# Low parts moved to VectorE, the close ahead of the row tiles, and an exact end of the search, in a routed two-layer kernel

**Trace summary.** One profiled execution on the slowest core, in us unless ns is written; L12 is line 12 of the kernel. 1 busy time (PEld: TensorE's weight loads), 2 busy tenths in 40 slices (PEclk: granted clock), 3 DMA queues, 4 the chain that ended last, 5 costly groups with the idle time before them and its releaser, 6 DMA issues. The chain is left out here.

```text
span 831.6 us, 16598 instructions
## 1 busy us (share of the span) xinstructions
PE 723.4 (87%) x4919; PEld 634.1 (76%) x4919; DVE 525.3 (63%) x1600; ACT 292.2 (35%) x743; POOL 400.9 (48%) x549
## 2 busy tenths in 40 slices
PE   0899999996549698897988899998899999999996
PEld 0799999994227684766857688786789899899996
DVE  5799999985657574856667544356456456464652
ACT  4322222220024250422415255462345255254440
POOL 6788888882025641542725475646043223340441
PEclk9999999996659899897999999999999999999999
DMA  8977766723351332332303334355572515633610
GB/s 270 228 190 189 189 189 189 189 84 117 98 164 60 109 106 64 101 93 76 106 11 122 119 86 158 92 170 181 163 235 78 156 55 154 211 100 115 197 34 19
DMA packets 99638, 109.55 MB, mean 132 GB/s; under 512 B 39053, under 2 KB 83726, under 8 KB 99568
## 3 DMA queue, kind: packets, MB, share of 16 engines
q1 hardware_dynamic: 88384, 84.27, 35.8%
q0 software_dynamic: 4080, 12.61, 4.7%
q10 hardware_dynamic: 7104, 11.80, 4.3%
HBM read 89.45 MB, written 20.02 MB: 132 GB/s over the span
## 5 line engine op out<-in xcount | busy, mean ns | idle before, releaser
L535 POOL TENSOR_TENSOR parts_w2l<-all_w,parts_w2h 128x320 fp32r<-128x320 f32 x128 | 110.2, 893 | 111.0 <-ACT parts_w2h L522 110.3
L609 DVE SCALAR_TENSOR_TENSOR l_hl<-bank,l_hh 128x384 fp32r<-128x384 f32 (+1 forms) x138 | 78.2, 567 | 95.1 <-ACT l_hh L605 88.4
L605 ACT ACTIVATE l_hh<-bank 128x384 fp32r<-128x384 f32 (+1 forms) x138 | 68.8, 498 | 120.5 <-PE bank L576 106.0
L529 POOL TENSOR_TENSOR parts_w1l<-all_w,parts_w1h 128x384 fp32r<-128x384 f32 x64 | 63.2, 1011 | 91.8 <-ACT parts_w1h L515 78.3
L572 PE MATMUL bank<-l_xh,parts_w1h 128*128 128x384 f32 x256 | 90.9, 355 | 5.1 <-DVE l_xh L565 3.5
L573 PE MATMUL bank<-l_xl,parts_w1h 128*128 128x384 f32 x256 | 86.7, 339 | 0.0
L574 PE MATMUL bank<-l_xh,parts_w1l 128*128 128x384 f32 x256 | 86.6, 338 | 0.0
L1395 PE MATMUL bank<-parts_w2h,l_hh 128*128 128x320 f32 x192 | 72.3, 377 | 4.2 <-POOL parts_w2l L535 2.9
L596 PE MATMUL bank<-parts_w2h,l_hh 128*128 128x320 f32 x232 | 74.4, 321 | 0.6 <-DVE l_hl L609 0.5
L598 PE MATMUL bank<-parts_w2h,l_hl 128*128 128x320 f32 x232 | 71.6, 309 | 0.0
L597 PE MATMUL bank<-parts_w2l,l_hh 128*128 128x320 f32 x232 | 71.5, 308 | 0.0
(11 more groups left out here) (265 smaller groups left out, 1794.6 us busy)
## 6 DMA issues: line engine op xcount, KB each, us to landing
all_w<-in_moe_w SPq DMA_DIRECT2D x16, 1024.0 KB
all_w<-in_moe_w SPq DMA_DIRECT2D x10, 1280.0 KB
all_w<-in_moe_w SPq DMA_DIRECT2D x32, 256.0 KB
all_w<-in_moe_w ACTq DMA_DIRECT2D x6, 1280.0 KB
att_kT<-in_kT SPq DMA_DIRECT2D x24, 256.0 KB, 2.8
att_qD<-in_qT SPq DMA_DIRECT2D x48, 128.0 KB, 3.2
att_qT<-in_qT SPq DMA_DIRECT2D x24, 256.0 KB, 3.2
rows<-parts_pad SPq DMA_DIRECT2D x8, 483.0 KB, 7.9
```

The source lines that it names most:

```text
L535: ops.tensor_tensor(sh.w2l[:, r, p, :], sh.w2[:, p, :], sh.w2h[:, r, p, :].bitcast(FP), ALU.subtract).then_inc(sh.w2_low, 1)
L605: return nc.scalar.activation(hh, src, ACT.Relu)
L609: return nc.vector.scalar_tensor_tensor(hl, src, 0.0, hh.bitcast(FP), ALU.max, ALU.subtract)
```

**Starting point.**

| | us |
|---|---|
| three timed runs, median | 837.79 (834.17 to 848.54) |
| profiled execution | 833.47 |
| its span | 831.6 |
| PE busy in the span | 723.4 |
| DVE, POOL, ACT busy | 525.3, 400.9, 292.2 |
| mean granted TensorE clock | 0.945 |

**Task.**

```
attention: a gated recurrent attention, B=4, H=8, S=768, D=40  ->  x of 3072 rows x 320
layer 1 (_moe_ref):  logits = x @ w_gate                       # 3072 x 8
    for (token, expert) in order of falling logit:             # greedy
        if token has no expert and expert has < 384 tokens: assign
    out[mask_e] = relu(x[mask_e] @ w1[e]) @ w2[e]              # 320 -> 1024 -> 320
layer 2 (_moe2_ref): expert = argmax of its own logits, out = gate * relu(x @ w1[e]) @ w2[e]
```

**Patch.** The search gets a second end. `reached` marks counts of at least 384 and, in a second row, of at least 385; `codes` adds both, with weights that are powers of 4 instead of 2. A pivot at which exactly one expert has exactly 384 has a code equal to that expert's weight; where the lower bound is such a pivot, `inside` is driven negative and the flag becomes zero, though tokens may lie between the bounds.

The part of `close` that splits off the tokens becomes `split_off`, which runs in `decide`: ahead of the flag in the first round inside an expert (`decide(True)`), behind it elsewhere.

VectorE, not POOL, makes the first matrix's low parts; ScalarE makes all eight high parts ahead of `logits_copy`; `close` comes ahead of the row tiles; `route` comes ahead of row tile 1 (or 0); row tile 1 gets bank 7, and tile 2 waits for tile 0 only; `totals` moves from (2, 2) to (1, 5); `places` moves into the next expert's first column tile, and with it POOL's scatter. Several steps move one column tile later. The diff without the renaming of `pow2` to `pow4` and the declarations:

```diff
@@ POOL
             gather(0)
-            low_w1(0, range(0, LATE))
-            for p in range(LATE, FT):
-                pool.wait_ge(up_psum, p - 1)
-                low_w1(0, (p,))
             for e in range(NE):
-                low_w2(e, range(0, 5))
+                low_w2(e, range(0, 3))
+                if e >= 2:
+                    scatter(e - 2, range(CT), e - 2)
+                low_w2(e, range(3, 6 if e else FT))
                 if e + 1 < NE:
                     gather(e + 1)
-                low_w2(e, range(5, FT))
-                if e + 1 < NE:
-                    low_w1(e + 1, range(FT))
-                if 0 < e < NE - 1:
-                    scatter(e - 1, range(CT), e - 1)
+                if e:
+                    low_w2(e, range(6, FT))
@@ ACT
-                    if f == (6 if e == 0 else 2) and e + 1 < NE:
+                    if f == (6 if e == 0 else 3) and e + 1 < NE:
                         sides(e + 1)
-                high_w1(e + 1, range(0, 3 if e + 1 < NE else FT))
+                high_w1(e + 1, range(FT))
                 if e:
                     logits_copy(e - 1)
                 keep(e, 0)
                 if e + 1 < NE:
                     row_tile(e + 1, 0)
-                    high_w1(e + 1, range(3, 6))
+                    keep(e, 1)
                     row_tile(e + 1, 1)
-                    keep(e, 1)
-                    high_w1(e + 1, range(6, FT))
                     row_tile(e + 1, 2)
@@ DVE
-                V.tensor_scalar(reach[:, :], p_b[0:NE, 0:P], float(CAP), None, ALU.is_ge).then_inc(reach_ready, 1)
+                V.tensor_scalar(reach[:, 0, :], p_b[0:NE, 0:P], float(CAP), None, ALU.is_ge)
+                V.tensor_scalar(reach[:, 1, :], p_b[0:NE, 0:P], float(CAP + 1), None, ALU.is_ge).then_inc(reach_ready, 1)
...
-                d()
-                V.tensor_tensor(inside[:, :], pivot[:, :], lower[:, :], ALU.is_gt).then_inc(inside_ready, 1)
                 V.tensor_tensor_reduce(hit[:, :], hit[:, :], p_b[:, 0:P], 1.0, 0.0, ALU.mult, ALU.max, fresh[:, :])
                 d()
+                V.tensor_scalar(exact[:, :], code_p[:, :], fresh[:, :], -float(4 * P), ALU.is_equal, ALU.mult)
+                d()
+                V.scalar_tensor_tensor(inside[:, :], pivot[:, :], lower[:, :], exact[:, :], ALU.is_gt, ALU.add).then_inc(inside_ready, 1)
...
+            def split_off():
+                V.tensor_scalar(same[:, :], eid[:, :], star[:, :], None, ALU.is_equal)
+                d()
+                V.scalar_tensor_tensor(split[:, 1, :], v[:, :], lower[:, :], same[:, :], ALU.is_equal, ALU.mult)
+                V.scalar_tensor_tensor(split[:, 0, :], v[:, :], lower[:, :], same[:, :], ALU.is_gt, ALU.mult)
+                d()
+                with nc.allow_low_precision("counts up to NT are exact"):
+                    V.tensor_reduce(counts2[:, :], split[:, :, :], AX.X, ALU.add)
+                V.tensor_tensor_scan(tie_rank[:, :], one_t[:, :], split[:, 1, :], 0.0, ALU.mult, ALU.add)
+            def decide(first):
+                d()
+                if first:
+                    split_off()
                 dve.wait_ge(in_psum, dve.snap(rnd) + 1)
-                V.tensor_copy(flag[:, :], p_a[0:1, 0:1]).then_inc(flag_ready, 1)
+                V.tensor_scalar(flag[:, :], p_a[0:1, 0:1], 0.0, None, ALU.max).then_inc(flag_ready, 1)
+                if not first:
+                    split_off()
@@ DVE, slots 0 and 1
                 more()
+                close(k)
                 if k == AHEAD - 1:
-                    for j in range(CT):
-                        row_tile(0, j)
-                close(k)
+                    low_w1(0, range(0, 4))
+                    row_tile(0, 0)
+                    low_w1(0, range(4, 6))
+                    row_tile(0, 1)
+                    low_w1(0, range(6, FT))
+                    row_tile(0, 2)
@@ DVE, an expert's up phase and boundary
-                    elif e + 1 < NE:
-                        if f == 0:
+                    else:
+                        if f == 0 and e >= 2:
+                            places(e - 2, e - 2, slice(0, CT), p_s[:, 32:32 + CT * NE])
+                        if f == 1 and e + 1 < NE:
                             list_bases(e + 1)
                             if k:
                                 matches()
-                        if f == 1 and k:
+                        if f == 2 and k:
                             choices()
-                        if f == 4:
+                        if f == 5 and e + 1 < NE:
                             list_rows(e + 1)
-                        if k and f and f != 4:
-                            compare(f - 1 if f < 4 else f - 2)
+                        if f >= 3 and k:
+                            compare(f - 3)
...
+                elif k:
+                    compare(5)
+                low_w1(e + 1, range(0, 2) if k else range(FT))
                 if k:
                     reached()
+                    low_w1(e + 1, range(2, 4))
                     bounds()
-                    decide()
+                    decide(True)
                     more()
+                    close(k)
+                    low_w1(e + 1, range(4, 7))
+                elif e:
+                    route(e - 1, slice(0, CT), p_s[:, CAP:CAP + CT * NE])
                 if e + 1 < NE:
                     row_tile(e + 1, 0)
                 if k:
-                    close(k)
+                    low_w1(e + 1, range(7, FT))
+                if k and e:
+                    route(e - 1, slice(0, CT), p_s[:, CAP:CAP + CT * NE])
                 if e + 1 < NE:
                     row_tile(e + 1, 1)
-                if e:
-                    route(e - 1, slice(0, CT), p_s[:, CAP:CAP + CT * NE])
+                    row_tile(e + 1, 2)
                 if k:
                     listed_tokens(k)
-                if e + 1 < NE:
-                    row_tile(e + 1, 2)
@@ PE
+                T.matmul(p_b[:, 0:P], code_w[:, :], reach[:, 0, :], start=True, stop=False)
+                T.matmul(p_b[:, 0:P], code_w[:, :], reach[:, 1, :], start=False, stop=True).then_inc(reach_psum, 1)
...
-                else:
-                    pe.wait_ge(xT_done, CT * e + j)
-                transposes(T, p_T, raw[:, e % 2, j, :], ident).then_inc(xT_psum, 1)
+                if j == 2:
+                    pe.wait_ge(xT_done, CT * e + 1)
+                transposes(T, p_row[j], raw[:, e % 2, j, :], ident).then_inc(xT_psum, 1)
...
-                    if f == (3 if e == 0 else 0):
+                    if f == (3 if e == 0 else 1):
...
+                        if (j, f) == (1, 5) and k:
+                            totals(k)
-                        if (j, f) == (2, 2) and k:
-                            totals(k)
-                        if (e, j, f) == (NE - 1, 2, 5):
+                        if (e, j, f) == (NE - 1, 2, 7):
                             last_ranks(0)
...
-            busy(8)
+            busy(3)
             last_ranks(2)
```

More of the change, by code:

```diff
@@ L759, in scatter @@
                                             None).then_inc(scattered, 16)
-            def low_w1(s, pieces):
-                for p in pieces:
-                    split_low_w1(nc, pool, nc.gpsimd, sh, s, s % 2, p)
             def low_w2(s, pieces):
@@ L973, in close @@
                 d()
-                V.scalar_tensor_tensor(split[:, 1, :], v[:, :], lower[:, :], same[:, :], ALU.is_equal, ALU.mult)
-                V.scalar_tensor_tensor(split[:, 0, :], v[:, :], lower[:, :], same[:, :], ALU.is_gt, ALU.mult)
-                d()
-                with nc.allow_low_precision("counts up to NT are exact"):
-                    V.tensor_reduce(counts2[:, :], split[:, :, :], AX.X, ALU.add).then_inc(counts_ready, 1)
-                V.tensor_tensor_scan(tie_rank[:, :], one_t[:, :], split[:, 1, :], 0.0, ALU.mult, ALU.add)
                 V.tensor_tensor(M[:, :, :], M[:, :, :], per_tile(closing[:, :]), ALU.add)
```

33 lines of the change are left out of this document (15 added, 18 removed).

**Outcome.** Run time went down by 3.3%.

The changed kernel takes 810.27 us (median of 4 runs, 808.20 to 813.01), the kernel before in the same comparison 840.18 (834.17 to 848.54): ratio 0.967, 95% interval 0.960 to 0.974. The profiled execution is 809.32 us with a span of 807.5 and a mean clock of 0.959, against 833.47, 831.6 and 0.945. Some executions of a kernel run some per cent longer at a lower clock, and the ratios here are taken over the others alone.

What follows compares the result with a forecast made beforehand. TensorE's work was taken as the floor, with search rounds, waits around VectorE and a low clock above it in the first layer. Terms summed to -25.1 us from 833.5, so 808.4; adjusted for the median, 810 us, range 799 to 824.

Steps and rivals of the forecast that it cites:

- exact end: Slot 5's search, inside expert 3: one round goes, ten flags instead of 11; -10.3 us.
- five boundaries: Ends of experts 0 to 4: each 5.0 us shorter, -25 us; half clock in experts 0 to 2 costs +5.5.
- expert 0 before its boundary: Expert 0 up to its boundary: waits for POOL's low parts and small stalls go, 29.9 to 24.7 us; -5.2 us.
- slots 0 and 1: Searches ahead of expert 0: three longer rounds, `split_off` and low pieces delay its start; +3 us.
- new costs in experts 1 to 4: Later last compare and flag, 1.2 us each, and two repeated rounds 0.8 us longer each; +6.4 us.
- experts 5 and 6: Earlier `route` saves 1.63 us each, late `low_w2` pieces cost 2.1 each; +1 us for both.
- expert 7 to the second layer: The tail: chain of `places` and `route` hardly changes, a wait of 0.6 us goes; -0.5 us.
- The Trainium skill's rule on the moved pieces: VectorE's low parts beside POOL may wait out a POOL piece: 26 pieces, 10 us, outside the sum, within the upper end.
- A: Half clock behind the flag waits of five searches takes 15 us instead of 5.5; 820 us; chance 0.14.
- B: The exact end doesn't fire for slot 5: +10.3 us and a longer round's cost, 821 us; chance 0.05.
- C: VectorE's 56 extra pieces in experts 0 to 6 become the bound, kernel slower, 843 to 860 us; chance 0.05.
- D: Clock holds at 1.00 through the boundaries and expert 0 stays near 29 us; 800 us; chance 0.16.

Runs made afterwards that it cites:

- fills: Changed kernel plus unread filling matmuls in TensorE's waits: searches ahead of expert 0, last rounds of slots 2 to 4, expert 0's `n_run` and pivots; 804.79 us.
- low_on_pool: Changed kernel, but POOL again makes the first matrix's low parts for slots 1 to 7, right behind low_w2 piece 7; 843.62 us, ratio 1.010.
- close_late: Changed kernel with `close` and low pieces 4 to 6 back behind row tile 0 and `totals` back at (2, 2); 817.88 us, ratio 0.969.
- one_bank: Changed kernel with all three row tiles through one PSUM bank again, each transposition behind the previous tile's low part; 814.44 us, ratio 0.973.
- exact_only: Kernel before with only the exact end's edits of `reached`, `codes`, `bounds` and the flag; 829.46 us, ratio 0.985.
- clock_fill: Changed kernel plus unread filling matmuls in TensorE's waits of the last rounds of slots 2, 3 and 4; 806.44 us, ratio 0.958.
- later_flag: Changed kernel with the count, `codes`, `any_inside`, `decide`, `totals` and row tile 0 placed later in experts 0 to 4; 808.90 us, ratio 0.968.
- scatter_last: Changed kernel with `places` behind the fourth `low_hidden` and POOL's three scatters behind low_w2 piece 7; 821.36 us, ratio 0.975.

**Why the prediction was right, point by point.**

The time came out at 810.27 against 810. The sum to the second layer came out too, -25.7 us against -25.1, but several terms are off and cancel, so that the closeness is luck. The second layer, not touched, took 1.6 us more in this profile.

| term | predicted | measured |
|---|---|---|
| exact end, from `any_inside` to `logits_back` of expert 3 | -10.3 | -10.4 |
| five boundaries, clock included | -25 + 5.5 | -25.8 |
| expert 0 before its boundary | -5.2 | -2.2 |
| slots 0 and 1, to the start of expert 0 | +3 | +1.9 (+1.55 from the first compare) |
| new costs in experts 1 to 4 | +6.4 | +10.0 |
| experts 5 and 6 | +1 | -0.25 |
| expert 7 to the second layer | -0.5 | +0.9 |

- **The exact end** has size and place as predicted; ten flags. Taking it out again costs 12.5 us rather than 10.3 + 0.8, the boundary behind it included.
- **The boundaries** were sized too small. They went from 11.7, 13.3, 13.5, 12.6 and 12.7 us to 7.8, 8.2, 8.5, 6.9 and 6.65; I had 6.7 to 7.5 plus clock. Of the 6.3 us by which the term is off, 2.9 are the price of the clock, put at 5.5: with the clock held at 1.00, the boundaries of experts 1 and 2 gain 1.1 us together, since VectorE is nearly as late as TensorE there, and that of expert 0 1.6 (in fills). The other 3.4 are the boundaries themselves: those of experts 1 and 2 were 13.3 and 13.5 us before, not 12.6, and without a repeated round one takes 6.65 to 6.9 now, not 7.5. VectorE's chain in expert 4, from the close to the last row tile, took 7.0 us where I had 7.2, with the close of 1.4 us in it. The reason given for the slow close, POOL's pieces, agrees with the traces; that such a wait can last for a whole run of pieces, as in low_on_pool, the prediction didn't have.
- **The order** was rightly given weight only in part. I put the gain down to the close's speed; close_late shows another 2.1 to 2.3 us in the boundaries of experts 3 and 4 from its place and that of the steps that moved with it, and one_bank some 1.2 us per expert from the second bank, of which the prediction said only that tile 2 isn't late.
- **Expert 0 before its boundary** gained 2.2, the weak end of the range given. The wait of 2.86 us for POOL's low parts went; in its place the waits grew for the flag (1.12 to 1.85 us), the pivots (0.29 to 1.53), the count (0.60 to 0.86) and `inside` (0.58 to 0.79). The forecast had only the flag's. Expert 0 is 35.5 us, not near 31 as it said.
- **Slots 0 and 1** cost less: +1.9, of which 0.4 lie before the first compare. The longer rounds are 0.5 us each in exact_only, where I had 0.8, and the start of expert 0 hangs on the gather of its rows, which the sum named but counted with no slack.
- **New costs in experts 1 to 4** were too small by 3.6 us: they are 1.1, 3.4, 2.3 and 3.2. The term left out `places` and `gates` at the head of the up phase, 1.9 and 1.3 us of VectorE's, which hold up `low_hidden` (PE waits 0.40, 0.73 and 0.56 us in expert 4), and POOL's `low_w2` pieces beside them, some 1.8 us of stretched operations there. The trace of before showed `places` behind the boundary too, where TensorE's one wait on `low_hidden` in expert 4 was 0.21 us. Moving it does not help, as VectorE is the bound.
- **Experts 5 and 6**: the wait for `low_w2` that I had at 2.1 us each is 0.42 and 0.33; the gain of 1.63 from `route` was eaten by waits on `low_hidden` instead (0.67 and 1.06 us in expert 5, 1.18 in expert 6), which I didn't foresee.
- **The Trainium skill's rule on the moved pieces** was left out of the sum. It did bite: pieces beside POOL took up to 2.45 us against a median of 0.549. But in experts 3 and 4 TensorE has no wait of 0.15 us or more for the codes that come behind them, so leaving them out of the time was right there. The prediction didn't apply the rule to the operations at the head of the up phase, where it does show in TensorE's waits.
- **Rivals.** A (the clock) happened at a fifth of its size, some 2.6 us by clock_fill and fills. B did not. C, VectorE as the bound, is true of experts 1 to 4, as later_flag shows, without making them slower. D asked for a clock of 1.00 in the boundaries and expert 0; `fills` brought both nearly about and gave 804.8, not 800.

**What to carry over.**

An engine's operation that looks stretched by a neighbour on another engine may in truth wait for that neighbour's whole run, so put no long unbroken run of POOL's SBUF work beside a chain of small VectorE operations; here eight pieces put there cost 32.7 us in the experts, more than the 28.5 that the change had gained. Where TensorE waits on a flag, ask which engine's circle the wait belongs to: moving TensorE's side of it changed nothing, an earlier place in VectorE's order changed each expert by a microsecond or two. And when a prediction comes out, check its terms one by one: this one had errors of 6.3 us one way and of 3.6 and 3.0 the other.

**What the runs showed of the hardware.**

- A VectorE operation of 128x24 elements, SBUF to SBUF, took 0.24 us with POOL idle and 4.1 to 7.65 us where it met an unbroken run of eight POOL subtractions (7.7 us), until the run ended; two forms of it did the same. Operations of the same size in the kernel before (L974, L975) got through such a run after one piece, in 0.88 and 1.03 us; both outcomes occur. Operations with a PSUM operand in the same run took their usual 0.29 and 0.35 us.
- Eight VectorE low parts in expert 6 of the changed kernel took 5.64 us, against 4.20 for the eight in expert 7; one of them, which met POOL's two `low_w2` pieces, took 2.35 us of it. In expert 3 the one that met two pieces took 1.85 us. Both ended 0.4 us after POOL's second piece, and the others took their usual time.
- The same instructions of expert 0 took 35.4 us in the changed kernel and 38.2 in scatter_last, with a granted clock of 1.00, 0.59 and 1.00 in the one and 0.50 in the other in three windows of 3 us (from 264, 285 and 288 us). With TensorE's waits filled, in fills, it was 1.00 over the whole expert, which took 33.9.
